# Probabilities turned by VectorE and a scratch tensor in DRAM, values' product with stacked keys in an attention and two-MLP kernel

### Which function is being tuned?

```python
k_p = k.reshape(B, H, 72, 8, D).mean(axis=3)
v_p = v.reshape(B, H, 72, 8, D).mean(axis=3)
scores = q @ k_p.T / 8; attn = softmax(scores, axis=-1)       # 576 x 72 a head
x = (attn @ v_p) as [4608, 512]
h = x @ w1_in;  x = where(h > 0, h, exp(min(h, 0)) - 1) @ w1_out     # 512 -> 2048 -> 512
h = x @ w2_in;  out = (P(h) / Q(h)) @ w2_out      # cubic over 1 + |b0||h| + |b1|h^2
```

### What does the change do?

The 72 keys of a head are taken as 64 + 8. The first 64 of two heads fill 128 partitions, so that one chunk belongs to one pair of heads; the last 8 of four heads make 32 rows, stacked three times (96 partitions) so that hi hi, hi lo and lo hi are one matmul. A pair of heads takes 3 + 1 matmuls. VectorE transposes the probabilities in blocks of 32 by 32; SyncE stores the blocks to a DRAM tensor and loads them back with keys on partitions. In the prologue TensorE still transposes, the queries as well. Pieces start at steps 0, 3, 6 in place of 0, 4, 8; the values are loaded, summed and split later in a pair.

```diff
+SMAIN = 64
+SREM = SP - SMAIN
+NR = 2
+NPT = KT + NR
-KV_STEPS = [2, 3, 5, 6, 7, 9, 10, 11, 13, 14]
+KV_AT = [(0, 2), (0, 5), (0, 8), (0, 9), (0, 10), (0, 11), (0, 14), (0, 15), (1, 2), (1, 5), (1, 8)]
+SC_STEPS = [0, 3, 6]
...
+    p_dram = nc.dram_tensor("p_t", (2 * H + NR, TR, AT), F32, kind="Internal").ap()
+    p_main = p_dram[0:2 * H, :, :].rearrange("(m a) c t -> (a c) m t", m=KT)
+    p_rem = p_dram[2 * H:, :, :].rearrange("g c t -> c g t")
...
+            def turn_probs(b, half, i):     # SyncE
+                n = steady_no(b, half, i)
+                sp.wait_ge(prob_t_done, n + 1)
+                ...
+                for j in range(NTR):
+                    sp.dma_start(p_dram[:, :, j * TR:(j + 1) * TR].rearrange("j c t -> c j t"),
+                                 prob_t[j * TR:(j + 1) * TR, :].rearrange("c (j t) -> c j t", t=TR)
+                                 ).then_inc(prob_t_out, 16)
+                cols = slice(i * AT, (i + 1) * AT)
+                sp.wait_ge(prob_t_out, n * PT_OUT + PT_OUT)
+                sp.wait_ge(pv_psum, b * 8 + 4 * (half + 1))
+                sp.dma_start(pt_lo[:, 0:KT, cols].bitcast(F32), p_main).then_inc(pt_in, 16)
+                for c in range(3):
+                    sp.dma_start(pt_lo[c * TR:(c + 1) * TR, KT:NPT, cols].bitcast(F32), p_rem
+                                 ).then_inc(pt_in, 16)
...
+                    if f - 3 in SC_STEPS:               # SyncE, in unit()
+                        turn_probs(b, half, SC_STEPS.index(f - 3))
...
             def prob_v(b, half, m):         # TensorE
-                ops = [(vb, pt, m + j, j) for j in range(2)
-                       for vb, pt in ((vb_hi, pt_hi), (vb_lo, pt_hi), (vb_hi, pt_lo))]
-                for n, (vb, pt, c, j) in enumerate(ops):
-                    last = mm(bank[:, 0:UN], vb[:, j, m, :, :].rearrange("p a d -> p (a d)"),
-                              pt[:, c, :], start=(n == 0), stop=(n == len(ops) - 1))
-                last.then_inc(pv_psum, 1)
+                for n, (vb, pt) in enumerate(((vb_hi, pt_hi), (vb_lo, pt_hi), (vb_hi, pt_lo))):
+                    mm(bank[:, 0:UN], vb[:, m, :, :].rearrange("p a d -> p (a d)"), pt[:, m, :],
+                       start=(n == 0), stop=False)
+                mm(bank[:, 0:UN], vb_rem[0:AT, m // 2, m % 2, :, :].rearrange("p a d -> p (a d)"),
+                   pt_lo[0:AT, KT + m // 2, :], start=False, stop=True).then_inc(pv_psum, 1)
...
-                        if f in (3, 7, 11):             # TensorE, in unit()
-                            prob_transpose(b, half, f // 4)
...
+            def prob_transpose(b, half, i): # VectorE, at steps 2, 5, 8
+                dve.wait_ge(prob_done, att_no(b, half, i) + 1)
+                ...
+                main, rem = main_rem(prob[0:AT, :])
+                nc.vector.transpose(prob_t[0:AT, 0:H * SMAIN].rearrange("p (h s) -> p h s", h=H), main)
+                nc.vector.transpose(prob_t[0:AT, H * SMAIN:].rearrange("p (h s) -> p h s", h=H), rem
+                                    ).then_inc(prob_t_done, 1)
...
-                        if f in (3, 7, 11):             # ScalarE, in unit(); VectorE's prob_lo likewise
-                            prob_hi(b, half, f // 4)
+                        if f - 5 in SC_STEPS:
+                            prob_hi(b, half, SC_STEPS.index(f - 5))
...
-                        if half == 1 and f in (3, 4, 7, 8):     # GpSimd, after ga_split_lo of the step
-                            values_expand(b, (3, 4, 7, 8).index(f))
+                        if half == 1 and f == 11:
+                            for g in range(NR):
+                                values_expand(b, g)
...
-            for r in range(NAT - 1):        # ScalarE, prologue: the query loads in 24 transfers
-                for j in range(4):
-                    for i in range(NTR):
-                        ...
```

More of the change, by code:

```diff
@@ L39 @@
 PAIRC = 2 * SP
-NPIECE = 2 * NC
+SMAIN = 64
+SREM = SP - SMAIN
+NR = 2
+NPT = KT + NR
+NPIECE = NC + NPT
+KV_INC = [16] * (NC + KT) + [48] * NR
+KV_CUM = [sum(KV_INC[n] for n in range(j % 2, j + 1, 2)) for j in range(NPIECE)]
+KV_TOT = [sum(KV_INC[par::2]) for par in range(2)]
 TB = 512
@@ L49 @@
 QINC = 16 * 4 * NTR
+PT_IN = 16 * 4
+PT_OUT = 16 * NTR
 ELAG = 2
@@ L95, in build @@
     reg_r = at[0]
[L96 to L101, removed]
+    pt_hi = nxt("pt_hi", [NPT, UN], F32R)
+    pt_lo = nxt("pt_lo", [NPT, UN], F32R)
+    vb_hi = nxt("vb_hi", [KT, 2, D], F32R)
+    vb_lo = nxt("vb_lo", [KT, 2, D], F32R)
+    vb_rem = nxt("vb_rem", [NR, 2, 2, D], F32R)
+    vr_hi = nxt("vr_hi", [NR, D], F32R)
+    vr = nxt("vr", [NR, D], F32)
     xa_hi, xa_lo = [None, None], [None, None]
@@ L141, in build @@
     out_sb = place("out_sb", [4, DM], F32, reg_f + 20480)
-    first_w = NF - 9
+    first_w = NF - 11
     at[0] = base + 4 * 2 * DM * first_w
     kv_raw0 = nxt("kv_raw0", [NPIECE, POOL * D], F32)
-    q_raw0 = nxt("q_raw0", [NAT, KT, NTR, TR], F32)
+    q_raw0 = nxt("q_raw0", [NAT, DM], F32)
     q_ts = [q_t] + [nxt(f"q_t{i}", [KT, AT], F32) for i in (1, 2)]
-    probs = [prob] + [nxt(f"prob{i}", [NC * P], F32) for i in (1, 2)]
+    probs = [prob] + [nxt(f"prob{i}", [ROWS], F32) for i in (1, 2)]
+    prob_s = [nxt(f"prob_s{i}", [H * SMAIN + NR * AT], F32) for i in range(NAT)]
     assert at[0] <= base + 4 * 2 * DM * NF
@@ L183, in build @@
     zeroed = sem("zeroed")
+    r_mask_step = sem("r_mask_step")
     w_hi_done = sem("w_hi_done")
@@ L192, in build @@
     vb_done = sem("vb_done")
+    qt_psum = sem("qt_psum")
     qt_done = sem("qt_done")
+    prob_t_done = sem("prob_t_done")
+    prob_t_out = sem("prob_t_out")
+    pt_in = sem("pt_in")
     scores_psum = sem("scores_psum")
@@ L233, in build, with steady_no, main_rem @@
     out_done = sem("out_done")
+    def steady_no(b, half, i):
+        return b * 6 + (3 * half + i)
+    def main_rem(t):
+        hs = t.rearrange("p (h s) -> p h s", h=H)
+        return hs[:, :, 0:SMAIN], hs[:, :, SMAIN:SP]
     def att_no(b, half, i):
@@ L264, in load_kv @@
                 if not (isinstance(b, int) and b == 0 and j < 2):
[L265 to L270, removed]
+                    sp.wait_ge(kv_summed, b * NPIECE + (NPIECE + max(j - 1, 0)))
@@ new lines, in load_kv, with load_piece @@
+                load_piece(b + 1, j, kv_raw[:, j % 2, :], kv_in[j % 2])
+            def load_piece(bn, j, dst, landed):
+                one = slice(bn, bn + 1) if isinstance(bn, int) else bass.ds(bn, 1)
+                if j < NC:
+                    rows = P if j < NC - 1 else LASTROWS
+                    src = kv_rows[0][one, j * P:j * P + rows, :]
+                    sp.dma_start(dst[0:rows, :], src.rearrange("b r n -> (b r) n")).then_inc(landed, 16)
+                elif j < NC + KT:
+                    m = j - NC
+                    src = v_heads[one, 2 * m:2 * m + 2, 0:SMAIN, :]
+                    sp.dma_start(dst, src.rearrange("b h s n -> (b h) s n")).then_inc(landed, 16)
+                else:
+                    g = j - NC - KT
+                    src = v_heads[one, 4 * g:4 * g + 4, SMAIN:SP, :].rearrange("b h s n -> (b h) s n")
+                    for c in range(3):
+                        sp.dma_start(dst[c * TR:(c + 1) * TR, :], src).then_inc(landed, 16)
@@ new lines, in turn_probs @@
+            def turn_probs(b, half, i):
+                n = steady_no(b, half, i)
+                sp.wait_ge(prob_t_done, n + 1)
+                sp.sem_inc(sp_waited, 1)
+                if not (isinstance(n, int) and n == 0):
+                    sp.wait_ge(pt_in, n * PT_IN)
+                    sp.sem_inc(sp_waited, 1)
+                for j in range(NTR):
[4 more added lines that the diff above has]
+                sp.wait_ge(prob_t_out, n * PT_OUT + PT_OUT)
+                sp.sem_inc(sp_waited, 1)
+                sp.wait_ge(pv_psum, b * 8 + 4 * (half + 1))
+                sp.sem_inc(sp_waited, 1)
+                sp.dma_start(pt_lo[:, 0:KT, cols].bitcast(F32), p_main).then_inc(pt_in, 16)
+                for c in range(3):
+                    sp.dma_start(pt_lo[c * TR:(c + 1) * TR, KT:NPT, cols].bitcast(F32), p_rem
+                                 ).then_inc(pt_in, 16)
@@ L314, in unit @@
                             load_q(b, r)
-                    if half == 0 and not (known and b == PAIRS - 1):
-                        if f == 0:
+                    if f - 3 in SC_STEPS:
+                        turn_probs(b, half, SC_STEPS.index(f - 3))
+                    if not (known and b == PAIRS - 1):
+                        if half == 0 and f == 0:
                             load_kv(b, 0)
                             load_kv(b, 1)
-                        if f in KV_STEPS[:NPIECE - 2]:
-                            load_kv(b, KV_STEPS.index(f) + 2)
+                        if (half, f) in KV_AT[:NPIECE - 2]:
+                            load_kv(b, KV_AT.index((half, f)) + 2)
             for j in range(NPIECE):
```

(166 more changed lines are left out.)

54 lines of the change are left out of this document (31 added, 23 removed).

### Where does the old version spend its time?

One profiled execution on the slowest core, in us unless ns is written; L12 is line 12 of the kernel. 1 busy time (PEld: TensorE's weight loads), 2 busy tenths in 40 slices (PEclk: granted clock), 3 DMA queues, 4 the chain that ended last, 5 costly groups with the idle time before them and its releaser, 6 DMA issues. The chain is left out here.

```text
span 1804.5 us, 30773 instructions
## 1 busy us (share of the span) xinstructions
PE 1774.1 (98%) x10738; PEld 1609.5 (89%) x10738; DVE 1186.0 (66%) x1999; ACT 926.0 (51%) x1730; POOL 547.3 (30%) x536
## 2 busy tenths in 40 slices
PE   6999999999999999999999999999999999999998
PEld 6999999999999999999999787888887888788887
DVE  6864655646546555465445887777777777777775
ACT  2533333333333333333336778676767676767675
POOL 2323332333333323333223232222222222222222
PEclk8999999999999999999999999999999999999999
DMA  9310211202111121021015101010101010101000
GB/s 231 82 37 21 65 28 46 52 11 77 26 40 46 28 62 38 22 66 27 19 44 167 50 1 47 1 47 1 47 1 48 1 47 1 48 1 47 1 24 24
DMA packets 134537, 75.45 MB, mean 42 GB/s; under 512 B 87280, under 2 KB 111856, under 8 KB 134384
## 3 DMA queue, kind: packets, MB, share of 16 engines
q1 hardware_dynamic: 130928, 73.06, 14.5%
q10 hardware_dynamic: 3456, 0.39, 0.2%
HBM read 54.53 MB, written 18.87 MB: 41 GB/s over the span
## 5 line engine op out<-in xcount | busy, mean ns | idle before, releaser
L1050 POOL TENSOR_TENSOR ga_lo<-g_a,ga_hi 128x288 fp32r<-128x288 f32 x256 | 209.1, 817 | 632.0 <-ACT ga_hi L619 632.0
L1056 POOL TENSOR_TENSOR gb_lo<-g_b,gb_hi 128x512 fp32r<-128x512 f32 x144 | 189.2, 1314 | 540.0 <-ACT gb_hi L662 540.0
L453 PE MATMUL hid<-xa_hi,w_hi 128*128 128x288 f32 x1024 | 307.4, 300 | 5.6 <-DVE w_lo L790 4.4
L453 PE MATMUL hid<-xa_hi,w_lo 128*128 128x288 f32 x1024 | 302.4, 295 | 0.0
L453 PE MATMUL hid<-xa_lo,w_hi 128*128 128x288 f32 x1024 | 301.9, 295 | 0.0
L466 PE MATMUL acc<-ga_hi,w_hi 128*128 128x288 f32 x1024 | 284.8, 300 | 0.0
L467 PE MATMUL acc<-ga_hi,w_lo 128*128 128x288 f32 x1024 | 279.8, 295 | 0.0
L613 ACT ACTIVATE e_a<-e_a 128x288 f32<-128x288 f32 x256 | 113.5, 443 | 303.4 <-DVE e_a L876 302.8
L876 DVE TENSOR_SCALAR e_a<-hid 128x288 f32<-128x288 f32 x256 | 116.3, 454 | 185.8 <-PE hid L453 184.0
L503 PE MATMUL acc<-w_hi,gb_hi 128*128 128x512 f32 x576 | 229.4, 398 | 3.3 <-ACT x_sb L627 2.5
L488 PE MATMUL hid<-xb_hi,w_hi 128*128 128x512 f32 x576 | 227.3, 395 | 2.2 <-issue 2.2
(11 more groups left out here) (91 smaller groups left out, 3373.5 us busy)
## 6 DMA issues: line engine op xcount, KB each, us to landing
x_t<-x_sb SPq DMA_DIRECT2D x64, 144.0 KB, 1.8
xb_lo<-x_t SPq DMA_DIRECT2D x9, 1024.0 KB, 5.6
out<-out_sb SPq DMA_DIRECT2D x36, 256.0 KB, 2.0
q_raw<-in_q SPq DMA_DIRECT2D x552, 16.0 KB, 1.7
kv_raw<-in_k SPq DMA_DIRECT2D x32, 256.0 KB, 2.6
kv_raw<-in_v SPq DMA_DIRECT2D x32, 256.0 KB, 2.6
w_raw<-in_moe_w_in SPq DMA_DIRECT2D x32, 256.0 KB, 3.6
w_raw<-in_moe_w_out SPq DMA_DIRECT2D x32, 256.0 KB, 4.3
```

The costliest lines, as they stand in the source:

```text
L453: last = mm(hid[f % 2][:, 0:UN], w[:, f, c * P:(c + 1) * P], x[half][:, c, :], start=(n == 0), stop=(n == 3 * KT - 1))
L1050: nc.gpsimd.tensor_tensor(ga_lo[:, f % 2, :], g_a[:, f % 2, :], ga_hi[:, f % 2, :].bitcast(F32), ALU.subtract).then_inc(ga_lo_done, 1)
L1056: nc.gpsimd.tensor_tensor(gb_lo[f // 2 % 2][:, f % 2, :], g_b[:, f % 2, :], gb_hi[f // 2 % 2][:, f % 2, :].bitcast(F32), ALU.subtract).the ...
```

### How fast was the old version?

| | us |
|---|---|
| median of 3 runs (1805.7 to 1809.28) | 1807.51 |
| the profiled execution | 1806.21 |
| its span | 1804.5 |
| TensorE busy, whole span | 1774.1 (98%) |
| VectorE / ScalarE / GpSimd busy | 1186.0 / 926.0 / 547.3 |
| 100 to 850 us (first MLP and attention): TensorE / VectorE / ScalarE busy | 748.98 / 429.22 / 258.08 |
| 60 to 100 us (first unit): TensorE / VectorE busy of 40 | 35.82 / 35.24 |
| landing of a 16 KB query load, of a 144 KB store of the first MLP's output | 1.7, 1.8 |

### What did the forecast say?

The prediction took TensorE to bound the kernel: 1807.5 us, less 36 us leaving its stream, plus 15 us of waits, gave 1786.5 us, taken as 1790 us for slightly slower landings; range 1768 to 1825 us.

### What happened to the run time?

The edit cost 6.0% of the run time.

The changed kernel takes 1915.01 us (median of 4 runs, 1911.09 to 1919.33), the kernel before 1806.61 us (4 runs): ratio 1.0599, 95% interval 1.0571 to 1.0628. It is 108 us slower. The profiled execution took 1916.77 us, its span is 1915.0.

What follows compares the result with a forecast made beforehand.

Steps and rivals of the forecast that it cites:

- 2.4 us a unit leave TensorE's stream.: TensorE, each unit: removing three turns of the probabilities (0.45 us each) and eight matmuls (0.13 us each) saves 2.4 us.
- The trip takes an estimated 7 us.: Probabilities' turn through DRAM: three stores and four loads, with two landings of about 1.8 us, make an estimated 7 us.
- The third piece's values are ready about 1 us after TensorE wants them.: Values' product, 13th step: query loads on SyncE make the third piece slip, ready about 1 us after TensorE wants it.
- 15 us return in all: Over the 15 units behind the prologue: late values, about 1 us each, give back 15 us of the gain.
- GpSimd's values about 1 us late in the second unit of a pair: Second unit of a pair: GpSimd's values come after ga_lo, about 1 us later than TensorE wants them.
- The prologue gains as much as the first unit loses: Prologue, with fewer query loads, gains about the 3 us more that nearly full VectorE has to do in the first unit.
- The strongest way to the other side, stores that land several us late: Stores of 128-byte pieces land late; TensorE waits 4 us a unit, 60 in all: 1830 us. Chance of slower: 0.23.
- the 36 us: Gain forecast from TensorE's shorter stream over the 15 units behind the prologue, before 15 us were given back.

### Why was the prediction wrong?

It forecast 1790 us and a gain; the kernel takes 1915.01 us against 1806.61. The main cause: the probabilities come back from DRAM too late, those of a unit's third piece for the values' product and those of the second piece for the first MLP's next step. Their turn stands in SyncE's queue behind query loads and, in VectorE's program, behind the split of the piece before, which waits for that piece's own trip through DRAM. TensorE then waits 6.8 us a unit (3.8 us at the values' product, 2.4 us for the first MLP's ELU output, 0.6 us inside that product) and loses another 2.4 us a unit to a lower clock. With the value loads spread over more engines in all four, the two orders measure:

| | splits at steps 5, 8, 11, transposes behind them | splits at 7, 9, 11, transposes ahead |
|---|---|---|
| queries between the turns | 1895.99 us | 1905.49 us |
| queries behind the turns | 1858.71 us | 1810.86 us |

The same trip, transfers and arithmetic are in all four. Both orders have to change: together they give 85 us, nearly all of the 86 us that leaving out the stores to DRAM and the loads back gives (1809.87 us, without any exchange of keys between partitions).

Point by point:

- **"2.4 us a unit leave TensorE's stream."** Borne out within some tenths, but no run shows it as time. With the waits and the time lost to the lower clock taken off, a unit is 58.8 us of TensorE before and 56.5 to 57.0 us in the changed kernel and its variants. With the stores and loads through DRAM left out a unit takes 59.5 us, of which 2.0 us are waits and 0.8 us are lost to the clock (behind one wait it was granted 0.68, then 0.69 for 3 us).
- **"The trip takes an estimated 7 us."** Right: from the first store to the split that waited for the last landing it took 6.2 to 8.5 us, 7.0 in the mean of 39 pieces; a store lands in a median of 2.2 us, a load in about 2.
- **"The third piece's values are ready about 1 us after TensorE wants them."** This step failed. The sum counted the query loads, 5.7 us between two turns, but not what the pieces do to each other. From a piece's scores to its first store the changed kernel takes 12.2, 14.8 and 16.8 us for the first, second and third piece (means of 13 units, from the timelines of TensorE and SyncE). From the third piece's first store to the end of VectorE's split are 8.8 us (mean of 13), and undisturbed the product comes an estimated 18.7 us after the third scores (20.9 us with the trip left out, less its wait of 2.2 us), so the stores have to start by about 9.9 us; they start 6.9 us late. I took VectorE's transposes as free to run at their step. They stand behind a split that waits for a landing, and end 8.6, 12.1 and 14.3 us after the scores of the first, second and third piece. SyncE comes free later still, 1.2 to 3.7 us after the transposes in all 26 second and third pieces; in one third piece they end at 434.17 us, and SyncE is free at 436.2.
- **What the sum left out altogether: a late second piece.** I had looked only at the values' product. The split of the second piece waits for its landing on ScalarE and VectorE, and the first MLP's ELU stands behind it in both programs: 31.8 us of TensorE's 88.6 us of waits over 13 units. With the query loads put behind the turns alone, the part of these that waits for VectorE fell from 28.6 to 9.6 us, more than any other wait.
- **"15 us return in all", at 1 us a unit.** The price of a wait was mis-sized too. After a wait TensorE's granted clock is at the lower of its two levels: behind one of 5.74 us it was 0.50, the matmuls were 0.24 us apart in place of 0.13, and the usual distance came back 4.7 us later. This is 2.4 us a unit beside the 6.8 us of waits; I had not counted it.
- **GpSimd's values about 1 us late in the second unit of a pair.** Right in kind: with the trip left out, TensorE waits 2.2 us for them in every second unit. They follow ga_lo in GpSimd's order, and ga_lo follows ScalarE's ga_hi. With the trip in place the same wait grew to as much as 5.7 us, since ScalarE's split, waiting for the landing, stands ahead of ga_hi.
- **The prologue gains as much as the first unit loses.** Wrong. The first unit loses 4.5 us (3 expected), but the prologue loses 15.1 us. The values' new loads have two heads as their outermost dimension and run on 2 of 16 DMA engines (share 0.13, about 52 GB/s), and VectorE works on the softmax only behind the last piece. Issued one head at a time, the same bytes put the first unit's scores back from 63.98 to 49.63 us (48.85 before), and the kernel takes 1895.99 us.
- **The strongest way to the other side, stores that land several us late.** The waits came, and larger than the 4 us named, but not from landings: a store of blocks lands in 2.2 us.

What stays open: with both orders changed, TensorE still waits 2.2 us a unit and loses 0.8 us to the clock, which is more than the shorter stream gives, and the time is 1810.86 us, 0.2% above that of the kernel before. Whether the 36 us could be had by bringing the values and the last split forward, and the load of keys behind the third turn, was not tried.

### What carries over to other kernels?

Taking work off the bounding engine is worth its busy time only if what replaces it arrives on time, and lateness has to be followed through every in-order program on the way: one wait on a landing also holds all that stands behind it, here ScalarE's ga_hi, VectorE's g_a, GpSimd's values and the next piece's transposes. Before moving a step to DMA, write down for each queue what is issued ahead of it, here at 0.48 us an issue, and put transfers with a late deadline behind those with an early one. For a transfer, look at the outermost dimension: two heads there ran on two engines here.

### What did the runs show of the hardware that I had not expected?

- A wait on TensorE costs more than itself. Behind one of 5.74 us some 16 matmuls ran 0.24 us apart, at a granted clock of 0.50; over a unit the lower clock took 2.4 us beside 6.8 us of waits.
- A short operation of VectorE can last as long as one on GpSimd. The low part of the values' remainder (96 partitions by 128 elements, all operands in SBUF) took 0.35 us in the prologue, with GpSimd idle, and 0.79 to 0.81 us in the units, each time beside work on GpSimd: one ran from 439.58 to 440.38 us, GpSimd's ga_lo from 439.35 to 440.24. The addition of a constant to 8 elements a row, 0.17 us in the prologue, took 0.69 us (429.17 to 429.86) beside a ga_lo that ended at 429.83. The Trainium skill, "SBUF — State Buffer", section "SBUF: two separate sides", says that VectorE and GpSimd share a pair of ports which one of them holds for a whole instruction; these rows fit that, though no run here takes GpSimd's work away.
